# One block for the experts and the last stage, an earlier turning back, and products of the identity on TensorE

### What does this kernel compute?

```python
# 1: gated linear attention with a complex decay
for t in range(S):
    ar, ai = (a_re_n[:, :, t, :, None], a_im_n[:, :, t, :, None])
    new_re = ar * S_re - ai * S_im
    new_im = ar * S_im + ai * S_re
    kv = np.einsum('bhd,bhe->bhde', k[:, :, t], v[:, :, t])
    S_re, S_im = (new_re + kv, new_im)
    y[:, :, t] = np.einsum('bhd,bhde->bhe', q[:, :, t], S_re)
# 2: each row goes to one of eight experts
expert_idx = np.argmax(logits, axis=1)
for e in range(E):
    mask = expert_idx == e
    h = np.maximum(x[mask] @ w1[e], 0.0)
    out[mask] = gate_w[mask, None] * (h @ w2[e])
# 3: the last stage
h = np.maximum(np.maximum(x @ w1, x @ w2), x @ w3)
return (h @ w_out).astype(np.float32)
```

### What does the change do?

Four things are changed. The programs of the last stage are appended to those of the experts' block, and its tiles yT1 and top lie over the experts' xT, hidT and half of hid. VectorE waits for the experts' scatters ahead of its first copy of an output. At n == NU = 24, turn_back(22) stands ahead of outputs(23) on TensorE and copy_x(21) ahead of mask(23, 1) on VectorE. TensorE gets products of the identity with itself at five places, whose results nobody reads.

```diff
@@ attention, vector @@
                 if has(p + 3):
                     hold_a_re(p + 3)
+                if n == NU:
+                    copy_x(n - 3)
                 mask(n - 1, 1)
                 k_parts(n + 1)
                 if has(p + 2):
                     tangent_squared(p + 2)
                 frac_turns(n + 3)
-                copy_x(n - 3)
+                if n != NU:
+                    copy_x(n - 3)
@@ attention, tensor @@
+            def idle_products(count):
+
+                for i in range(count):
+                    pe.matmul(psS[:, 0], ident[:], ident[:], start=True, stop=True)
+
             pe.wait_ge(en_ready, 1)
             for a in range(NPAIR):
                 ins = pe.transpose(psE[:, a], en_wide[:, a], ident[0:E, 0:E])
...
             pe.wait_ge(init, 1)
             pe.wait_ge(cleared, 1)
             pe.wait_ge(back_ready, 1)
+            idle_products(40)
             phase_sum(0)
             phase_sum(1)
+            idle_products(15)
             decay_sum(0)
             decay_sum(1)
+            idle_products(40)
             phase_sum(2)
             turn_qk(0, 0)
...
                 scores(n, 0)
+                if n == NU:
+                    turn_back(n - 2)
                 outputs(n - 1)
                 turn_qk(n + 1, 0)
                 update(n + 1)
                 scores(n, 1)
-                turn_back(n - 2)
+                if n != NU:
+                    turn_back(n - 2)
@@ experts @@
+        last.take_memory(nc, ctx)
+        sb("rest_of_hid", [P, F // 2])
...
+        end_of_sp, end_of_pool, end_of_pe, end_of_act, end_of_dve = last.programs(ctx, xo, s_s, scattered, y_ready, NTILE)
...
+            def idle_products(count):
+
+                for i in range(count):
+                    pe.matmul(banks[5][:, 0:P], ident[:], ident[:], start=True, stop=True)
+
             pe.wait_ge(hot, 1)
             pe.matmul(psR, router.upper_less[:], onehot.rearrange("p e i -> p (e i)"), start=True, stop=False)
             pe.wait_ge(hot, 2)
             pe.matmul(psC, router.ones_m[:], incl[:, :, NI - 1], start=True, stop=True).then_inc(counted, 1)
             pe.matmul(psR, router.ones_m[:], incl.rearrange("p e i -> p (e i)"), start=False, stop=True
                       ).then_inc(ranked, 1)
+            idle_products(32)
...
             ins.then_inc(mapped, 1)
+            idle_products(25)
             pe.wait_ge(known, 1)
             turn_x(0, 0)
             up(0, 0)
...
             for f, j in last.EARLY:
                 last.up(pe, 0, 0, f, j)
+            end_of_pe(pe)
@@ last stage @@
-            block = ctx.enter_context(nc.Block())
...
             def copy_out(g, p, t):
+                if start(g) and t == 0:
+                    for i in range(2):
+                        dve.wait_ge(s_s[i], scattered[i])
                 if t == 0:
@@ gated_moe_kernel @@
-                last.run()
```

More of the change, by code:

```diff
@@ L1005, in sem @@
             return ctx.enter_context(nc.semaphore(name))
-        xT = [sb(f"xT{h}", [P, 2, KD, P], F32R) for h in range(2)]
-        hidT = [sb(f"hidT{h}", [P, FC, P], F32R) for h in range(2)]
-        hid = sb("hid", [P, F])
+        with ExitStack() as tile:
+            xT = [tile.enter_context(nc.sbuf_tensor(f"xT{h}", [P, 2, KD, P], F32R)) for h in range(2)]
+            hidT = [tile.enter_context(nc.sbuf_tensor(f"hidT{h}", [P, FC, P], F32R)) for h in range(2)]
+            hid = tile.enter_context(nc.sbuf_tensor("hid", [P, F], F32))
+        last.take_memory(nc, ctx)
+        sb("rest_of_hid", [P, F // 2])
         NE = NI * E
@@ L1057, in experts @@
         y_made, y_ready = sem("y_tile_made"), sem("y_tile_ready")
+        scattered = [16 * ((NTILE - p + 1) // 2) for p in range(2)]
+        end_of_sp, end_of_pool, end_of_pe, end_of_act, end_of_dve = last.programs(ctx, xo, s_s, scattered, y_ready, NTILE)
         block = ctx.enter_context(nc.Block())
@@ L1092, in _ @@
             last.load(sp, 0)
+            end_of_sp(sp)
         @block.gpsimd
@@ L1131, in _ @@
             for p in range(2):
-                pool.wait_ge(s_s[p], 16 * ((NTILE - p + 1) // 2))
+                pool.wait_ge(s_s[p], scattered[p])
+            end_of_pool(pool)
         @block.tensor
@@ L1274, in _ @@
             tiles(act, step)
+            end_of_act(act)
         @block.vector
@@ L1415, in _ @@
             tiles(dve, step)
+            end_of_dve(dve)
 def general_attention(nc, q, k, v, a_re, a_im, x_rows, x_out, ident):
@@ L1710, in made, with take_memory, programs @@
         return (g * self.FC + f) * 3 + j + 1
-    def run(self):
-        nc = self.nc
+    def take_memory(self, nc, ctx):
+        self.yT1 = [ctx.enter_context(nc.sbuf_tensor(f"yT1_{h}", [P, self.KD, BANK], F32R)) for h in range(2)]
+        self.top = ctx.enter_context(nc.sbuf_tensor("top", [P, 2, BANK], F32))
+    def programs(self, ctx, ob, s_s, scattered, y_ready, tiles):
+        nc, top = self.nc, self.top
         KD, FC, GT, DM, NGR = self.KD, self.FC, self.GT, self.DM, self.groups_n
@@ L1718, in run @@
         start, final = self.start, self.final
[L1720 to L1735, removed]
-            block = ctx.enter_context(nc.Block())
[L1739 to L1760, removed]
-                        pool.sem_inc(passed, 1)
[L1762 to L1819, removed]
@@ new lines, in sb, with sem @@
+        def sb(name, shape, dt=F32):
+            return ctx.enter_context(nc.sbuf_tensor(name, shape, dt))
+        def sem(name):
+            return ctx.enter_context(nc.semaphore(name))
+        token, gate = sb("token", [P, 2, GT], U32), sb("gate", [P, 2, GT])
+        s_o = [sem("out_stored0"), sem("out_stored1")]
+        s_gate = [sem("gates_gathered0"), sem("gates_gathered1")]
+        u_copied, u_two, u_max = sem("u_copied"), sem("u_two"), sem("u_max")
+        h_hi, h_lo = sem("hidden_hi"), sem("hidden_lo")
@@ new lines, in programs, with groups, end_of_sp, step @@
+        o_made, o_copied = sem("o_made"), sem("o_copied")
+        tokens_known, passed = sem("tokens_known"), sem("pool_passed_l")
+        def groups(eng, step):
+            step(0, 0)
+            with eng.Fori(0, (NGR - 2) // 2) as j:
+                step(j * 2 + 1, 1)
+                step(j * 2 + 2, 0)
+            step(NGR - 1, (NGR - 1) % 2)
+        def end_of_sp(sp):
+            def step(g, p):
+                if not final(g):
+                    sp.wait_ge(turned, (g + 1) * KD)
+                    sp.wait_ge(tokens_known, g + 1)
+                    self.load(sp, g + 1)
+            groups(sp, step)
@@ new lines, in end_of_pool, with tokens_of, store, step @@
+        def end_of_pool(pool):
+            def tokens_of(g, p):
+                pool.wait_ge(s_y, g * 16 + 16)
+                if not isinstance(g, int):
+                    pool.sem_inc(passed, 1)
+                pool.tensor_copy(token[:, p], self.yt[:, :, DM]).then_inc(tokens_known, 1)
+                pool.wait_ge(tokens_known, g + 1)
+                if not isinstance(g, int):
+                    pool.sem_inc(passed, 1)
+                for t in range(GT):
+                    pool.indirect_dma_start(out=gate[:, p, t:t + 1], out_offset=None, in_=self.gate_rows,
+                                            in_offset=bass.IndirectOffsetOnAxis(ap=token[:, p, t:t + 1], axis=0)
+                                            ).then_inc(s_o[t % 2] if start(g) and t >= 2 else s_gate[p], 16)
+            def store(g, p, t):
+                pool.wait_ge(o_copied, g * GT + t + 1)
+                if not isinstance(g, int):
+                    pool.sem_inc(passed, 1)
+                pool.indirect_dma_start(out=self.out, in_=ob[:, t % 2, 0:DM], in_offset=None,
+                                        out_offset=bass.IndirectOffsetOnAxis(ap=token[:, p, t:t + 1], axis=0)
+                                        ).then_inc(s_o[t % 2], 16)
+            def step(g, p):
+                if not start(g):
+                    for t in range(GT):
+                        store(g - 1, 1 - p, t)
+                if not final(g):
+                    if not start(g):
+                        for q in range(2):
+                            pool.wait_ge(s_o[q], g * (GT // 2) * 16 + 16)
+                        pool.sem_inc(passed, 1)
+                    tokens_of(g + 1, 1 - p)
+            pool.wait_ge(self.gates_out, 16)
+            tokens_of(0, 0)
+            groups(pool, step)
+            for t in range(GT):
+                store(NGR - 1, (NGR - 1) % 2, t)
+            for p in range(2):
+                pool.wait_ge(s_o[p], 16 * (NGR * GT // 2) + 16)
@@ L1820, in down, with end_of_pe @@
+        def end_of_pe(pe):
+            def down(g, p, t):
+                if final(g):
+                    pe.wait_ge(o_copied, g * GT + max(t - 1, 0))
+                    for f in range(FC):
+                        if t == 0:
+                            pe.wait_ge(h_lo, g * FC + f + 1)
+                        for n, (a, b) in enumerate(PASSES):
```

(158 more changed lines are left out.)

### Where does the old version spend its time?

The page is one execution under the profiler, slowest core; times in us unless marked ns, Lnnn a source line. Parts: engine busy times, 40 slices in busy tenths (PEclk is TensorE's granted clock), DMA queues, the critical chain, the costliest instruction groups (busy, mean ns, idle before and its releaser), DMA issues. The chain is left out here.

```text
span 903.2 us, 16249 instructions
## 1 busy us (share of the span) xinstructions
PE 830.4 (92%) x5552; PEld 724.3 (80%) x5553; DVE 491.0 (54%) x794; ACT 376.1 (42%) x583; POOL 180.5 (20%) x239
## 2 busy tenths in 40 slices
PE   2789999999919999999999999979999999999996
PEld 0567888888807899899989999868888888888886
DVE  4799999998577455455455332624332333323322
ACT  6898899998335334334324221422111111111110
POOL 4113222321011322322322221130011021202011
PEclk9799999999958999999999999999999999999999
DMA  9565676657404551451954111011001010100000
GB/s 180 102 123 125 124 147 130 132 142 181 166 26 168 190 185 36 183 183 35 174 149 142 41 47 61 27 36 35 10 28 43 18 44 19 50 17 17 9 27 35
DMA packets 172852, 81.05 MB, mean 90 GB/s; under 512 B 149188, under 2 KB 164428, under 8 KB 172792
## 3 DMA queue, kind: packets, MB, share of 16 engines
q1 hardware_dynamic: 166520, 63.30, 28.1%
q0 software_dynamic: 6272, 16.94, 6.7%
HBM read 64.40 MB, written 15.79 MB: 89 GB/s over the span
## 5 line engine op out<-in xcount | busy, mean ns | idle before, releaser
L1703 PE MATMUL ebank<-yT,w_part 128*128 128x512 f32 x648 | 158.2, 398 | 4.5 <-PEq L1000 4.5
L1703 PEld LDWEIGHTS ebank<-yT,w_part 128*128 128x128 f32 x648 | 123.2, 190 | 33.7 <-issue 4.9
L1152 PE MATMUL ebank<-w_part,xT 128*128 x558 | 141.6, 408 | 2.6 <-DVE xT L1294 1.4
L1184 PE MATMUL ebank<-w_part,hidT 128*128 x744 | 136.0, 338 | 2.1 <-DVE hidT L1305 2.1
L1184 PEld LDWEIGHTS ebank<-w_part,hidT 128*128 128x128 f32 x744 | 131.3, 188 | 5.3 <-issue 2.8
L1152 PEld LDWEIGHTS ebank<-w_part,xT 128*128 128x128 f32 x558 | 106.0, 194 | 26.4 <-issue 3.4
L1242 ACT ACTIVATE hidT<-ebank 128x512 fp32r<-128x512 f32 x62 | 33.7, 595 | 152.8 <-PE ebank L1166 152.7
L1856 ACT ACTIVATE top<-ebank 128x512 f32<-128x512 f32 x36 | 21.4, 598 | 153.8 <-PE ebank L1703 140.9
L1880 DVE TENSOR_TENSOR top<-ebank,top 128x512 f32<-128x512 f32 x36 | 24.9, 692 | 109.7 <-PE ebank L1703 99.3
L1775 POOL DMA_INDIRECT out_dram<-ob,token x24 | 23.3, 970 | 240.4 <-DVE ob L1900 240.4
L1703 PE MATMUL ebank<-yT,c_hi 128*128 128x512 f32 x216 | 62.4, 398 | 0.0
(11 more groups left out here) (239 smaller groups left out, 1498.6 us busy)
## 6 DMA issues: line engine op xcount, KB each, us to landing
wbuf<-in_moe_w_dram SPq DMA_DIRECT2D x16, 1536.0 KB, 8.8
yt<-y_rows SPq DMA_DIRECT2D x6, 770.0 KB
are<-in_a_re_dram SPq DMA_DIRECT2D x12, 384.0 KB, 3.7
aim<-in_a_im_dram SPq DMA_DIRECT2D x12, 384.0 KB, 5.1
kt<-in_k_dram SPq DMA_DIRECT2D x12, 384.0 KB, 4.2
qt<-in_q_dram SPq DMA_DIRECT2D x12, 384.0 KB, 5.7
vt<-in_v_dram SPq DMA_DIRECT2D x12, 384.0 KB, 4.2
x_rows<-xo SPq DMA_DIRECT2D x24, 192.0 KB, 3.3
```

Of the source, the lines that this page charges most:

```text
L1152: ins = pe.matmul(psH[b][:], xT[x_part][:, p, k], w1s[w_part][:, bass.ds(half, 1), k, b * BANK:(b + 1) * BANK].rearrange("p a f -> p (a f) ...
L1184: ins = pe.matmul(psY, hidT[h_part][:, c], w2s[w_part][:, bass.ds(half, 1), c].rearrange("p a d -> p (a d)"), start=n + c == 0, stop=n == ...
L1703: ins = pe.matmul(self.psU[f % 2][j][:], self.weight(j, a)[:, k, f * P:(f + 1) * P], self.yT(p, b)[:, k], start=n + k == 0, stop=n == 2 an ...
```

### How long did it take before?

| what | value |
|---|---|
| time before, median of 3 runs (lowest, highest) | 903.54 us (902.94, 906.05) |
| profiled execution, its time / its span | 904.94 us / 903.2 us |
| mean granted TensorE clock | 0.973 |
| TensorE busy | 830.4 us (92%) |
| VectorE / ScalarE busy | 491.0 us (54%) / 376.1 us (42%) |
| VectorE busy from 50 to 100 us | 49.77 us of 50 |
| granted clock 25 to 30, 30 to 35, 35 to 40 us | 0.57, 0.50, 0.91 |
| granted clock 250 to 255, 255 to 275 (each 5 us), 275 to 280 us | 0.59, 0.50, 0.68 |
| first and second product of an expert's first layer (18 instructions) | 7.26 us at 272.04, 4.46 us at 281.96 |

### What did the forecast say?

The attention stage was taken as bound by VectorE once running, after a 40 us chain through TensorE, ScalarE and VectorE, so a late start stays. Sum: +12 - 1.5 - 4 = +6.5 us, giving 910 us, range 904 to 916.

### Faster or slower?

Change in run time: +0.89%.

| | this kernel, median (lowest to highest) | the kernel before, run beside it | ratio, 95% interval |
|---|---|---|---|
| the change | 911.52 us (910.33 to 914.38) | 904.63 us | 1.0089 [1.0072, 1.0107] |
| the change again, on another chip | 910.26 us (909.32 to 912.59) | 901.39 us | 1.0094 [1.0077, 1.0110] |

The kernel is about 0.9% slower: 6.9 us by the first pair of medians, 8.9 us by the second. Neither interval reaches 1. The page of the profiled execution (912.7 us of span, 914.38 us of time) shows TensorE busier and yet the program longer. First line: the span; then busy time, share and instructions of each engine.

What follows compares the result with a forecast made beforehand.

Steps and rivals of the forecast that it cites:

- The first batch at half speed, then full: Attention prologue, behind the turned_back wait: 13 of 40 products take 6 us at half speed, 27 another 6: about 12 us.
- The 15 hold back the decay sums: Attention prologue: the batch of 15 products delays the decay sums by 1 to 2 us.
- the third batch (40) overfills its gap: Attention prologue: the second batch of 40 takes 8.8 us in a 5.75 us gap, costing 2 to 3 us more.
- the warm clock gives back 3 to 4 us: Attention prologue: the stretch up to 37.5 us, formerly at half speed, runs faster and regains 3 to 4 us.
- The routing gives 1 to 2 us: Routing: first expert product runs in 4.5 instead of 7.26 us, late products take some back; 1 to 2 us gained.
- The unit turned back early is worth nothing: End of attention: turning back the last unit but one early gains nothing, as VectorE still copies it behind the last outputs.
- The single block gains 4 us: Border between experts and last stage: TensorE's 4.52 us wait for the second block goes, 4 us gained.

### Why was the prediction right, and where its terms were off?

The prediction was 910 us, slower than before, by +12 us for products in the attention's prologue, -1.5 us in the routing and -4 us from the single block. The kernel takes 911.5 us against 904.6.

The main cause of the loss is the three batches of products of the identity in the attention's prologue. With these alone left out the kernel took 897.54 us beside 900.82 for the kernel before, a ratio of 0.9955; with them the ratio is 1.0089 and, measured again on another chip, 1.0094 (910.26 beside 901.39). The worst is the first batch of 40: it stands behind the wait for turned_back, the small matrix that VectorE copies for the first sums, and the phase sum behind it was ready in that very moment, so its 11.9 us went straight into the chain. With the same 40 products moved ahead of an earlier wait, where TensorE has nothing to do, the kernel took 900.60 us (ratio 1.0006): the place costs, not the work.

- **The first batch at half speed, then full, about 12 us.** Right: 11.89 us. The reading was that one product over 128 columns is two instructions of 0.11 us each at full speed and that TensorE ran at half speed from 16 us on. A batch of the same 40 products took 9.09 us at full speed later, 2.8 us less. The Trainium skill, page TensorE: Matmul & The Clock Gate, section "What's actually happening", says that the idle state is the throttled one, at 1.2 GHz, and that activity releases it. The trace agrees: the phase sum took 1.62 us behind the wait, and 0.81 us behind the batch.
- **The 15 hold back the decay sums, the third batch (40) overfills its gap, and the warm clock gives back 3 to 4 us.** Right in kind and in sum. The first phase sum came 11.4 us late and the third 15.4, so the 15 and the second 40 added 4.0 us; the warm clock gave 2.9 us back up to the first scores, 12.5 us late. The last turning back came 13.1 us late. VectorE is the limit in this stage (before the change busy for 49.77 of the 50 us from 50 to 100 us) and caught nothing up. The last 0.6 to 0.9 us of it came between the first scores and 60 us and was not followed further.
- **The routing gives 1 to 2 us.** Too small: 2.8 us in the trace. The forecast let the products end so late that they took some back. The first batch ended before VectorE's last maps were there, and the second held the first turn of an expert's rows back by about 0.6 us, most of which the turn got back by running in 0.49 instead of 0.87 us. The first expert product took 4.43 us instead of 7.26.
- **The unit turned back early is worth nothing.** Nearly: the delay shrank by 0.3 us there. The last unit's turning still waited 1.45 us for VectorE.
- **The single block gains 4 us, "ahead of a stage in which it never idles again".** This step failed. At the border it won more, 6.3 us: the 4.52 us of waiting and another 1.8 us since the products behind the wait had run at a lower granted clock (0.79). But the wait had been the end of the experts' block, and most of its cost was not removed, only moved to the end of the program, where nothing hides it. Behind the last store the program now ran for 11.1 us with nothing busy, before for 6.0 us. Net 1.2 us by the traces; with the single block as the only change the kernel took 898.98 us where the kernel before takes 900.82, 1.8 us less.

That the longer end is GpSimd's, and that it can be hidden, was then shown. With one more instruction on GpSimd, a drain (pool.drain()), added to the single block, in a place where GpSimd waits for VectorE anyway, the program ended 2.8 us behind the last store instead of 11.2, and the kernel took 892.33 us where the kernel before takes 901.39. What sets the length is argued only. Counted in the indirect transfers (gathers and scatters by a list of rows) that GpSimd had issued since that drain or since its block began, the end took 2.8 us with 8 of them, 6.0 us with 48, 11.1 us with 110; an estimate from these is 0.08 us for each transfer above about 2.1 us. But the time since then grows with the count, by estimate from the traces about 60, 305 and 640 us, and no run keeps one fixed and moves the other. That the time goes into the transfers' descriptors is not shown either. The Trainium skill, page DMA: Bandwidth & Descriptors, section "SWDGE vs HWDGE vs iDMA", says that for transfers issued from GpSimd its own cores write the descriptors into rings. No run here looks inside them.

The two terms that were off pulled against each other: the routing won 1.3 us more than forecast, the single block 2.8 us less in the traces. That the total came so near, +6.5 us forecast and +6.9 by the first medians, is in part luck. The sum of the traces' steps is +9.5 us, the difference of the two profiled executions (914.38 and 904.94); the medians differ by 6.9 and 8.9 us. The experts' stage alone, from its first product to that of the last stage, was between 302.7 and 309.4 us long in the traces, with no order by kernel. What moves it is open, and it limits how finely single terms can be read from one trace or one total: with the first batch left out the kernel took 904.77 us, with it moved ahead 900.60 us, though the first scores came at 40.84 and 41.10 us.

### What carries over to other kernels?

Work that only keeps TensorE's clock up must stand ahead of the wait that it is to fill, must end before the wait would, and is to be counted at the speed that TensorE has when it starts: behind the wait it is simply a delay, and a full one where a chain across engines starts there. Even well placed it can be worth nothing: with the first batch moved ahead the kernel took 900.60 us, without any of the attention's batches 897.54 us. When a block's border goes, look at what its end did for each engine and where that is now done. Where GpSimd issues many indirect transfers, try one drain in one of its own long waits before the end; here it was worth about 7 us (892.33 us where the kernel before takes 901.39, against 898.98 and 900.82 without it).

### What did the runs show of the hardware?

- The end of the program behind GpSimd's last store took 2.8, 6.0 and 11.1 us for 8, 48 and 110 indirect transfers of GpSimd since its drain or since its block began, by estimate 0.08 us for each. The experts' block of the kernel before, with 62, took 7.6 us from the end of its last scatter's row (584.52) to the next block (592.1), and the line gives 7.1 us. By the time since the block began (about 335 us there) a line through the shortest and the longest end gives 6.7 us, so the count fits a little better, but the runs do not decide it. One drain of GpSimd in a wait of 13.2 us left that wait as long as it was.
- The profile's granted clock can be wrong at the start. In the kernel before it showed 1.00 from 15 to 20 us, while the same phase sum took 1.62 us there and 0.81 us at 36.84 us. The duration of a known product is the better witness.
- In the kernel before, TensorE worked without a pause from 29.83 us on, and its products ran at the full clock from about 35.9 us (granted clock 0.50 from 30 to 35 us, 0.91 from 35 to 40 us). With 40 products ahead of a wait of 2.49 us, the sum behind the wait took 1.18 us and the next one 1.62 us: the clock fell back to half in between.
